# The first batch of a masked attention taken with its strided heads first, with the first masks and idle matmuls moved

## The diff under test

Batch 0 takes its pairs in the order 2, 3, 0, 1; batch 1 keeps 0, 1, 2, 3. GpSimd makes the strided mask before the local one, and the identity in bf16 has a semaphore of its own. The masks of unit 0 are put into their banks before the transposes of the first rows; those of later units stand where they stood. The opening idle matmuls are 9 in place of 10, two are put between the first transposes and the first scores, and the idle matmuls inside units run from unit 1 on in place of unit 3. Not shown: the same replacement of `% PAIRS` by `PAIR_OF` in `load_v`, `unit_shape`, `x_cols`, `queries`, `keys` and `values`.

```diff
@@ -25,6 +25,7 @@
 QT = 96
 HALF = S // 2
 ALLPAIRS = B * PAIRS
+PAIR_OF = (2, 3, 0, 1, 0, 1, 2, 3)
 UNITS = 2 * ALLPAIRS
 DC, FC = D // P, F // P
 TILES = N // P
@@ -70,7 +71,7 @@
 
 
 
-WARM_START, WARM_FIRST, WARM_FROM, WARM_LOCAL, WARM_STRIDED, WARM_GAP = 10, 6, 3, 1, 3, 3
+WARM_START, WARM_KEYS, WARM_FIRST, WARM_FROM, WARM_LOCAL, WARM_STRIDED, WARM_GAP = 9, 2, 6, 1, 1, 3, 3
 
 
 def spread(ap, axis, n):
@@ -382,7 +384,7 @@
 
         def load_rows(eng, g, n, src, into):
 
-            b, c = g // PAIRS, g % PAIRS
+            b, c = g // PAIRS, PAIR_OF[g]
             for h in range(2):
                 raw = qkraw[g % 2][:, n, :]
                 if c < LOCAL_PAIRS:
@@ -524,31 +526,30 @@
                 pool.wait_ge(pool_chain, n[0])
 
 
+            pool.iota(apart[:, :], pattern=[[-1, SP_ROWS]], base=SP_ROWS, channel_multiplier=1
+                      ).then_inc(apart_ready, 1)
             pool.memset(ident[:, :], 0.0).then_inc(pool_chain, 1)
             pool.memset(identb[:, :], 0.0).then_inc(pool_chain, 1)
-            pool.memset(mask_l[:, :, :, :], 0.0).then_inc(pool_chain, 1)
-            n[0] = 3
+            n[0] = 2
             pool.wait_ge(pool_chain, 1)
             pool.affine_select(out=ident[:, :], in_=ident[:, :], compare_op=ALU.not_equal, fill=1.0, base=0,
                                pattern=[[-1, P]], channel_multiplier=1).then_inc(ident_ready, 1)
-            pool.wait_ge(pool_chain, 3)
+            pool.wait_ge(pool_chain, 2)
             pool.affine_select(out=identb[:, :], in_=identb[:, :], compare_op=ALU.not_equal, fill=1.0, base=0,
-                               pattern=[[-1, P]], channel_multiplier=1).then_inc(mask_l_ready, 1)
-
+                               pattern=[[-1, P]], channel_multiplier=1).then_inc(identb_ready, 1)
+            pool.wait_ge(apart_done, 1)
+            pool.affine_select(out=mask_s[:, :], in_=mask_s[:, :], compare_op=ALU.is_ge, fill=NEG,
+                               base=0, pattern=[[-1, SP_ROWS]], channel_multiplier=1).then_inc(mask_s_ready, 1)
+            for i in range(2):
+                pool.memset(kT[i][:, 0:STRIDE], 0.0).then_inc(pad_ready, 1)
+
+            link(pool.memset(mask_l[:, :, :, :], 0.0))
             link(pool.affine_select(out=mask_l[:, :, :, :], in_=mask_l[:, :, :, :], compare_op=ALU.is_gt, fill=NEG,
                                     base=0, pattern=[[0, 2], [0, 3], [1, P]], channel_multiplier=-1))
             link(pool.affine_select(out=mask_l[:, :, :, :], in_=mask_l[:, :, :, :], compare_op=ALU.is_ge, fill=NEG,
                                     base=STRIDE, pattern=[[0, 2], [0, 3], [-1, P]], channel_multiplier=1))
             pool.affine_select(out=mask_l[:, 0, 0, :], in_=mask_l[:, 0, 0, :], compare_op=ALU.is_ge, fill=NEG,
                                base=-STRIDE, pattern=[[1, P]], channel_multiplier=0).then_inc(mask_l_ready, 1)
-            for i in range(2):
-                pool.memset(kT[i][:, 0:STRIDE], 0.0).then_inc(pad_ready, 1)
-
-            pool.iota(apart[:, :], pattern=[[-1, SP_ROWS]], base=SP_ROWS, channel_multiplier=1
-                      ).then_inc(apart_ready, 1)
-            pool.wait_ge(apart_done, 1)
-            pool.affine_select(out=mask_s[:, :], in_=mask_s[:, :], compare_op=ALU.is_ge, fill=NEG,
-                               base=0, pattern=[[-1, SP_ROWS]], channel_multiplier=1).then_inc(mask_s_ready, 1)
 
             for U in range(UNITS):
                 rows, tiles, w = unit_shape(U)
@@ -1045,7 +1046,7 @@
                 dve.wait_ge(qk_transposed, 4 * g + 2)
                 if g >= 2:
                     dve.wait_ge(scores_ready, 4 * (g - 1))
-                dve.tensor_scalar(T_cols(qT[g % 2], g % PAIRS, 0, 1), by(psX[1], SP_ROWS), DH ** -0.5, None, ALU.mult
+                dve.tensor_scalar(T_cols(qT[g % 2], PAIR_OF[g], 0, 1), by(psX[1], SP_ROWS), DH ** -0.5, None, ALU.mult
                                   ).then_inc(qT_dve, 1)
 
             def probs_T(U):
@@ -1529,14 +1530,18 @@
                                        qkraw[g % 2][:, n, (4 * half + t) * P:(4 * half + t + 1) * P], ident[0:SP_ROWS, 0:SP_ROWS])
                 ins.then_inc(qk_transposed, 1)
 
-            def scores(U):
-                g, c, half = U // 2, (U // 2) % PAIRS, U % 2
+            def masks(U):
+                c, half = PAIR_OF[U // 2], U % 2
                 rows, tiles, w = unit_shape(U)
                 m = mask_l[:, half, :, :] if c < LOCAL_PAIRS else spread(mask_s[:, :], 1, 4)
                 for h in range(2):
                     if exps_before(U, h):
                         pe.wait_ge(exp_ready, exps_before(U, h))
                     pe.matmul(by(psS(U, h)[0:rows], w, tiles * w), identb[0:rows, 0:rows], m, start=True, stop=False)
+
+            def scores(U):
+                g, c, half = U // 2, PAIR_OF[U // 2], U % 2
+                rows, tiles, w = unit_shape(U)
                 pe.wait_ge(qT_act, g + 1)
                 pe.wait_ge(qT_dve, g + 1)
                 pe.wait_ge(kT_ready, 2 * g + 2)
@@ -1672,16 +1677,21 @@
 
             pe.wait_ge(warm_ready, 1)
             keep_warm(WARM_START, banks[0])
+            pe.wait_ge(identb_ready, 1)
+            pe.wait_ge(mask_s_ready, 1)
+            masks(0)
             pe.wait_ge(ident_ready, 1)
             for n in range(2):
                 for half in range(2):
                     transpose_half(0, n, half)
-            pe.wait_ge(mask_l_ready, 2)
-            pe.wait_ge(pad_ready, 2)
+            keep_warm(WARM_KEYS, psS(1, 0))
             for U in range(UNITS):
                 g = U // 2
-                if U == 2 * LOCAL_PAIRS:
-                    pe.wait_ge(mask_s_ready, 1)
+                if U == 2 * PAIR_OF.index(0):
+                    pe.wait_ge(mask_l_ready, 1)
+                    pe.wait_ge(pad_ready, 2)
+                if U:
+                    masks(U)
                 scores(U)
                 if U:
                     transpose_probs(U - 1, 0)
@@ -1698,7 +1708,7 @@
                 if WARM_FROM <= U < ROUND:
 
                     pe.wait_ge(exp_ready, exps_before(U + 1, 0))
-                    keep_warm(WARM_LOCAL if g % PAIRS < LOCAL_PAIRS else WARM_STRIDED, psS(U + 1, 0))
+                    keep_warm(WARM_LOCAL if PAIR_OF[g] < LOCAL_PAIRS else WARM_STRIDED, psS(U + 1, 0))
                 if U >= FILL:
                     f = U - FILL
 
```

More of the change, by code:

```diff
@@ L300, in moe_stack_kernel @@
         small_in = sem("small_in")
-        ident_ready, mask_l_ready, pad_ready = sem("ident_ready"), sem("mask_l_ready"), sem("pad_ready")
+        ident_ready, identb_ready = sem("ident_ready"), sem("identb_ready")
+        mask_l_ready, pad_ready = sem("mask_l_ready"), sem("pad_ready")
         apart_ready, apart_done, mask_s_ready = sem("apart_ready"), sem("apart_done"), sem("mask_s_ready")
@@ L394, in unit_shape @@
         def unit_shape(U):
-            return (QT, 3, P) if (U // 2) % PAIRS < LOCAL_PAIRS else (SP_ROWS, 4, SP_ROWS)
+            return (QT, 3, P) if PAIR_OF[U // 2] < LOCAL_PAIRS else (SP_ROWS, 4, SP_ROWS)
         @block.sync
@@ L720, in x_cols @@
         def x_cols(t, U):
-            b, c, half = U // (2 * PAIRS), (U // 2) % PAIRS, U % 2
+            b, c, half = U // (2 * PAIRS), PAIR_OF[U // 2], U % 2
             if c < LOCAL_PAIRS:
@@ L765, in queries @@
                     act.wait_ge(scores_ready, 4 * (g - 1))
-                act.activation(T_cols(qT[g % 2], g % PAIRS, 0, half), by(psX[half], SP_ROWS), ACT.Copy,
+                act.activation(T_cols(qT[g % 2], PAIR_OF[g], 0, half), by(psX[half], SP_ROWS), ACT.Copy,
                                scale=DH ** -0.5).then_inc(qT_act, 1)
@@ L1039, in keys @@
                     dve.wait_ge(scores_ready, 4 * (g - 1))
-                dve.tensor_copy(T_cols(kT[g % 2], g % PAIRS, STRIDE, half), by(psX[half], SP_ROWS)
+                dve.tensor_copy(T_cols(kT[g % 2], PAIR_OF[g], STRIDE, half), by(psX[half], SP_ROWS)
                                 ).then_inc(kT_ready, 1)
@@ L1573, in values @@
                 if half == 0:
-                    n_v = sum(6 if j % PAIRS < LOCAL_PAIRS else 2 for j in range(g % 2, g + 1, 2))
+                    n_v = sum(6 if PAIR_OF[j] < LOCAL_PAIRS else 2 for j in range(g % 2, g + 1, 2))
                     pe.wait_ge(v_in[g % 2], 16 * n_v)
```

## The program it belongs to

```python
scores = scale * np.matmul(q, k.transpose(0, 1, 3, 2))
rel = pos[:, None] - pos[None, :]
mask_local = (rel >= 0) & (rel < stride)                      # stride = 32
mask_strided = (rel >= 0) & (pos[None, :] % stride == pos[:, None] % stride)
masks = np.stack([mask_local if h < H // 2 else mask_strided for h in range(H)], axis=0)
scores = np.where(masks[None, :, :, :], scores, -1000000000.0)
attn = np.exp(scores - scores.max(-1)) ; attn /= attn.sum(-1)
x = (attn @ v), heads side by side, (1152, 512)
x = moe(x)        # 8 experts, every row through each: relu(x @ w1[e]) @ w2[e], weighted
return moe2(x)    # 8 experts, top 2 for each row
```

## Baseline

| | |
|---|---|
| time, median of 3 | 1157.89 us (1154.61 to 1158.62) |
| the profiled execution | 1153.03 us, span 1151.3 us |
| TensorE matmul busy | 98% of the span |
| VectorE, ScalarE, GpSimd busy | 65%, 39%, 31% |
| chain that ended last | TensorE 91%, VectorE 3%, ScalarE 2%, DMA 1%, GpSimd 1% |
| granted TensorE clock, mean | 0.998 |

### Profiler output for the unedited kernel

One profiled execution on the slowest core, in us unless ns is written; L12 is line 12 of the kernel. 1 busy time (PEld: TensorE's weight loads), 2 busy tenths in 40 slices (PEclk: granted clock), 3 DMA queues, 4 the chain that ended last, 5 costly groups with the idle time before them and its releaser, 6 DMA issues.

```text
span 1151.3 us, 19464 instructions
## 1 busy us (share of the span) xinstructions
PE 1128.4 (98%) x7001; PEld 1003.3 (87%) x7001; DVE 745.7 (65%) x1342; ACT 447.4 (39%) x945; POOL 352.8 (31%) x383
## 2 busy tenths in 40 slices
PE   8889999999999999999999999999999999999997
PEld 5678998899999899999999899899989888898885
DVE  5776456776866876776777687452168655666563
ACT  4882134333433433443443443331143433434332
POOL 3332465542433333243333335200000322222221
PEclk9999999999999999999999999999999999999999
DMA  7715001411311321231131120260003656665653
GB/s 181 192 41 173 8 6 50 128 37 56 110 55 34 95 74 38 74 93 55 58 107 38 55 74 19 73 229 20 28 19 133 181 158 188 186 181 142 175 152 66
DMA packets 120554, 108.87 MB, mean 95 GB/s; under 512 B 23664, under 2 KB 95344, under 8 KB 120480
## 3 DMA queue, kind: packets, MB, share of 16 engines
q1 hardware_dynamic: 113624, 93.53, 26.6%
q0 software_dynamic: 5680, 14.06, 5.8%
q10 hardware_dynamic: 1176, 0.30, 0.1%
HBM read 96.95 MB, written 10.91 MB: 94 GB/s over the span
## 4 chain that ended last, share of the span: by engine, by line
PE 91%; DVE 3%; ACT 2%; issue 1%; DMA 1%; POOL 1%; SPq 0%; POOLq 0%; DVEq 0%; ACTq 0%
PE bank L1806 8%; PE bank L1807 8%; PE bank L1808 8%; PE bank L1760 8%; PE bank L1762 7%; PE bank L1764 7%; PE bank L1633 7%; PE bank L1635 7%; PE bank L1634 7%; PE bank L1619 6%; PE bank L1621 6%; PE bank L1620 6%; ACT prs L788 1%; PE bank L1891 1%; PE bank L1919 1%
## 5 line engine op out<-in xcount | busy, mean ns | idle before, releaser
L1806 PE MATMUL bank<-w2hi,hS 128*128 128x512 f32 x432 | 168.5, 390 | 0.0
L1807 PE MATMUL bank<-w2lo,hS 128*128 128x512 f32 x432 | 168.4, 390 | 0.0
L1808 PE MATMUL bank<-w2hi,hS 128*128 128x512 f32 x432 | 168.1, 389 | 0.0
L636 POOL TENSOR_TENSOR s<-u,s 128x256 f32<-128x256 f32 (+1 forms) x48 | 38.7, 806 | 328.8 <-DVE u L1290 328.8
L1633 PE MATMUL bank<-w2hi,hhi 128*128 128x512 f32 (+1 forms) x336 | 132.9, 396 | 0.0
L1635 PE MATMUL bank<-w2hi,hlo 128*128 128x512 f32 (+1 forms) x336 | 131.4, 391 | 0.0
L1634 PE MATMUL bank<-w2lo,hhi 128*128 128x512 f32 (+1 forms) x336 | 131.3, 391 | 0.0
L1760 PE MATMUL bank<-xhi,wop 128*128 128x320 f32 (+1 forms) x384 | 115.0, 300 | 1.9 <-ACT s L898 1.2
L1762 PE MATMUL bank<-xlo,wop 128*128 128x320 f32 (+1 forms) x384 | 113.5, 296 | 0.0
L1764 PE MATMUL bank<-xhi,wop 128*128 128x320 f32 (+1 forms) x384 | 113.4, 295 | 0.0
L1069 DVE SCALAR_TENSOR_TENSOR hlo<-bank,hhi 128x336 fp32r<-128x336 f32 (+1 forms) x112 | 58.5, 523 | 70.1 <-ACT hhi L929 41.4
(11 more groups left out here) (267 smaller groups left out, 2727.6 us busy)
## 6 DMA issues: line engine op xcount, KB each, us to landing
w1p<-in_moe_w_dram SPq DMA_DIRECT2D x96, 256.0 KB, 3.4
w1raw<-in_moe_w_dram SPq DMA_DIRECT2D x44, 512.0 KB, 5.4
w2raw<-in_moe_w_dram SPq DMA_DIRECT2D x44, 512.0 KB, 4.9
w2p<-in_moe_w_dram SPq DMA_DIRECT2D x48, 256.0 KB, 2.9
qkraw<-in_q_dram SPq DMA_DIRECT2D x16, 144.0 KB
out_dram<-ysb POOLq DMA_DIRECT2D x3, 768.0 KB, 10.4
x1rows<-acc SPq DMA_DIRECT2D x9, 256.0 KB, 2.0
qkraw<-in_k_dram SPq DMA_DIRECT2D x14, 144.0 KB
```

The lines of the kernel that those rows point to most:

```text
L1806: pe.matmul(y[:, :], hh, w2hi[:, f, :], start=(p == 0 and fi == 0), stop=False)
L1807: pe.matmul(y[:, :], hh, w2lo[:, f, :], start=False, stop=False)
L1808: ins = pe.matmul(y[:, :], hl, w2hi[:, f, :], start=False, stop=(p == POS - 1 and fi == 1))
```

## Forecast, written ahead of the run

TensorE was taken to bound most of the span, with latency setting the pace in the first 58 us or so. The sum was 1157.9 - 1.3, near 1156.5 us; predicted were 1156.4 us, range 1152.8 to 1160.0 us.

## Measured

Change in run time: -0.33%.

| | before | after |
|---|---|---|
| median | 1154.59 us (10 executions, 1153.14 to 1158.62) | 1151.28 us (10 executions, 1149.46 to 1153.09) |
| the profiled execution | span 1151.3 us | span 1149.9 us |
| matmul busy on TensorE | 98% | 98% |
| chain: TensorE, ScalarE, DMA | 91%, 2%, 1% | 93%, 1%, 0% |
| first scores begin, end | 10.01, 11.61 us | 7.65, 8.41 us |

The ratio of after to before is 0.9967, with a 95% interval of 0.9958 to 0.9977: 3.3 us, or 0.3%, faster. The median of before over ten executions is 3.3 us lower than that of its first three.

A forecast was written before the change was run, and what follows sets the result against it.

The forecast's parts named there:

- the price of the start: Before the first hidden blocks: q rows land sooner, so transposes and first scores come sooner, a gain of 1 to 1.5 us.
- transposes that begin sooner: At the start, behind nine idle matmuls and two masks: transposes start near 5.8 us in place of 6.35 us, gaining 0.5 us.
- scores at a better clock: First scores took 1.60 us, the second unit's 0.90 us; with fewer TensorE gaps, that 0.7 us may be saved in part.
- shorter maxima: In the start: a strided unit's maxima are a little shorter; no separate size given.
- The sentence that nothing is to be counted for moving units and for the idle matmuls inside units: Units moved between 20 and 40 us, and idle matmuls from unit 1 on fitting TensorE's waits for exponentials: both counted as nothing.
- The masks put ahead: At the start: masks were not on the chain, running during the copies of k; ahead, the two add about 0.5 us.
- The feared collision of transfers: Four local pairs in a row, small packets beside weight loads: k, v or weights about 4 us late, time 1162 us.

## Review

### Why the prediction was wrong

Forecast were 1156.4 us and a range of 1152.8 to 1160.0 us; measured were 1151.28 us. The direction and the place were right: a small gain, nearly all of it (3.2 of 3.5 us in the traces) made before the first scores end. The time fell out of the range for two reasons, a gain of 3.3 us where 1.3 to 1.5 us were expected, and a base that was high by as much: the forecast started from 1157.9 us, the median of three executions from 1154.61 to 1158.62 us, and ten executions of the kernel before put it at 1154.59 us. Either error alone would have left the time in the range: the forecast gain from the true base gives 1153.3 us, and the true gain from the forecast's base 1154.6 us. The base was bad luck; the gain was mis-sized.

**The main cause of the gain** is that the batch now begins with a strided pair, whose q and k arrive in pieces of 2 KB in place of 256 B, so that TensorE starts sooner and keeps its upper clock over the start. Fetched in pieces of 256 B again, with all else of the change kept, the kernel took 1155.86 us, a ratio to the kernel before of 1.0005: nothing of the gain was left. That overstates the pieces a little, since q then landed at 6.55 us and not at the 6.22 us of the kernel before. The kernel before with long pieces for its first pair and nothing else had a ratio of 0.9983, about half of the gain. (Both kernels fetch other rows of q and k than the attention needs, in the same number and amount.) The rest of the gain comes of a strided pair's cheaper copies and scores and of the clock, which the trace shows and no run isolates.

**The step that failed** is the price of the start, which was put at 1 to 1.5 us: 0.5 us for transposes that begin sooner, a part of 0.7 us for scores at a better clock, a little for shorter maxima. The trace reads 3.2 us, the end of the first scores moving from 11.61 to 8.41 us; four other traces with this opening end them at 8.69 to 9.05 us, so the start is worth 2.6 to 3.2 us. Term by term:
- The transposes begin 1.18 us sooner (6.35 to 5.17 us), where 0.5 us were expected. The idle matmuls and the masks were counted at the lower clock; in the profiled execution it rose during them, and the masks took 0.25 us in place of 0.5 us. In the four other traces with the same opening they began at 5.44 us once and at 5.77 us three times, where the prediction had put them (5.8 us), so this term is 0.6 to 1.2 us and was right in three traces of five.
- The clock gave 1.25 us, not a part of 0.7 us: 0.55 us in the two groups of four transposes on the path, which the sum left out, and about 0.7 us in the scores.
- The copies out of PSUM were left out. A strided pair's are written in one piece: q 0.69 to 0.42 us, k 1.20 to 0.83 us, together 0.64 us. This term stood at nothing without a reason. Strided scores are 0.16 us shorter as well (0.90 and 0.74 us at the same clock). With the transposes at 5.77 us the terms add up to 2.6 us, with 5.17 us to 3.2 us, which is what the traces read.

**The sentence that nothing is to be counted for moving units and for the idle matmuls inside units** was wrong by much more, in both directions, and the two errors cancelled, which was luck. With the order alone the median was 1155.49 us, ratio 1.0007: ten of twelve executions had mean clocks of 0.983 to 0.988, which by an estimate from what they lack to 0.998 is some 23 to 35 us at the lower clock (34 us in the traced one), and the two at 0.998 took 1149.8 us. The change with its idle matmuls from unit 3 on, not unit 1, took 1157.99 us: in the traced execution the granted clock was 0.50 from about 15 to 52 us. The prediction read ScalarE's 7.5 to 8.4 us of ten as the bound and took TensorE's time to be free. It is free only at the upper clock: at the lower one TensorE was busy for 33.9 of 35 us and a unit took 6.0 us in place of 4.5 us. The order and the idle matmuls inside units together gave 0.9961; the order alone gave 1.0007 and everything but the order 1.0002, so neither side gained anything alone. The idle matmuls make such a fall rare and not impossible: one of nine traces with them in units 1 and 2 still stood at 0.50 from about 29 to 36 us.

**The masks put ahead** were given no value, and the times do not contradict it: with the masks behind the transposes, ten opening idle matmuls and none before the scores, the ratio was 0.9961 (interval 0.9948 to 0.9974), so what this part adds is under 1.5 us. The traces hint at a worth the prediction did not see: with the new opening none of five fell to the lower clock before the first scores ended or just behind them, with the old one two of three did, and their first unit ended 0.6 to 2.8 us later. With the masks ahead and no idle matmuls before the scores, TensorE stood idle for 0.75 us there, the clock fell and the kernel took 1151.73 us, ratio 0.9980.

**The feared collision of transfers did not come.** They rose to 1.01 of the time at 40 to 50 us, and between 14 and 60 us TensorE waited for none of them. What came near it was the second pair's q: in three other traces with a strided pair first (the order alone; the change with idle matmuls from unit 3 on; the order with idle matmuls in the units and ahead of the last fills) TensorE waited 0.2 to 0.3 us for it near 9 us.

**A part was given back.** Of the lead of 3.5 us at 80 us, 1.0 us was lost at 82 to 86 us, where the clock fell behind a gap of 1.08 us, and 1.5 us at 813 to 817 us, where it fell behind 24 small matmuls; the kernel before passed both places without a fall in its trace. With four idle matmuls ahead of the last fills two traces had neither fall (1149.83 and 1150.48 us in two rounds, not clearly apart from the change). The kernel before pays for such falls too: in seven executions at a mean clock of 0.998 it took 1153.04 to 1154.31 us, and the change took 1149.46 us in its one, so at that clock it was 3.6 us or more ahead. What the traces do not settle is why one execution falls and another does not.

### What to carry to other kernels

Begin with the work whose first operands come in long pieces and need the cheapest copies; a start that waits for its data pays in the wait and again in the clock behind it. Before calling TensorE's time free in a stretch that another engine paces, work out the stretch with TensorE at half speed: if it is then the bound, put a few idle matmuls into its gaps with any reordering there, for tested without them it can look like a loss. Where executions of one kernel differ, list their mean clocks beside their times, since the best of them show what the edit is worth with the clock held.

### What the runs showed of the hardware

- The lower clock held for 37 us (about 15 to 52 us) while TensorE was busy for 4.6 to 5.0 of every 5 us with transposes, small matmuls and one to three idle ones in each unit. With three idle matmuls in each of units 1 and 2 eight of nine traces did not fall between 15 and 50 us, and one fell for about 7 us.
- A gap of 1.08 or 1.09 us on TensorE stood ahead of a fill in traces with a fall behind it (82.75 us after the change) and without (80.56 and 86.31 us before it, 77.03 us after it). Another fall had no gap ahead of it, only 24 matmuls of 16 columns in 2.8 us (813 us).
- Near the start the granted clock reads 1.00 while idle matmuls of 512 columns stand 0.43 us apart, where three of them later take 0.81 us in all. There the durations tell the level, not the column.
- The two issues of q took SyncE's queue 1.88 us with pieces of 256 B and 0.82 us with pieces of 2 KB, so short pieces delay a transfer before it has begun. "DMA: Bandwidth & Descriptors" of the Trainium skill, in its specifications, puts the least piece for full rate at 512 B; the traces agree in direction: q landed at 6.22, 6.43 and 6.55 us with pieces of 256 B, and at 4.89 and 5.31 us with pieces of 2 KB, and no run tried 512 B.
